# First MLP in units of 512 tokens, statistics in token rows, weights split by TensorE, levels in two halves

### What does this kernel compute?

```python
def _attn_ref(q, k, v, a_re, a_im):
    mag = np.sqrt(a_re * a_re + a_im * a_im)
    scale = np.minimum(mag, 0.999) / (mag + 1e-06)
    a_re_n, a_im_n = (a_re * scale, a_im * scale)
    for t in range(S):
        ar, ai = (a_re_n[:, :, t, :, None], a_im_n[:, :, t, :, None])
        new_re = ar * S_re - ai * S_im
        new_im = ar * S_im + ai * S_re
        kv = np.einsum('bhd,bhe->bhde', k[:, :, t], v[:, :, t])
        S_re, S_im = (new_re + kv, new_im)
        y[:, :, t] = np.einsum('bhd,bhde->bhe', q[:, :, t], S_re)

def _moe_ref(x, w_gate, w_val, w_out, rms_g):
    rms = np.sqrt(np.mean(x * x, axis=-1, keepdims=True) + 1e-06)
    xn = x / rms * rms_g
    g = xn @ w_gate
    silu = g * (1.0 / (1.0 + np.exp(-g)))
    return silu * (xn @ w_val) @ w_out

def _moe2_ref(x, w1, w2, w3, w_out):
    h = np.maximum(np.maximum(x @ w1, x @ w2), x @ w3)
    return h @ w_out
```

### What was edited?

The first MLP works in 6 units of 512 tokens (WIDE), each spread over two periods; a unit begins 2.5 periods behind the first of its two attention units, and its products are dealt out to the slots by SHARES. Gate and value have one bank of PSUM each, the output three. The mean of the squares is taken with the tokens on partitions (products with one column), its root and reciprocal on 128x2 elements, and TensorE spreads the result back to all partitions. The low part of a weight is now built by TensorE (eye times raw, minus eye times high part) and copied by ScalarE, in place of a subtraction on GpSimd; ScalarE waits for each of the three weights by itself. Each level's scaling and each transpose is done for four heads at a time, with semaphores of its own for each half. The steps of the polar form lie in other slots, and the order of some of them is changed.

```diff
+WT = 2 * UT
+WIDE = TOK // WT
+CYCLE = 2 * 26
+GROUP = 3 * KC
...
+SPLITS, at = {}, 0
+for period, slot, count in [(u, n, 1) for u in (0, 1) for n in (*range(4, 12), *range(17, 25))] + [(2, n, 1) for n in range(4, 8)]:
+    SPLITS[period, slot] = (at, count)
+    at += count
...
+SHARES = (8, 7, 3, 7, 10, 5, 7, 9, 3, 7, 6, 7, 2)
+MULT_AFTER = False
+AFTER_GATE, AFTER_VALUE, AFTER_MULT = 0, 1, 1
...
-        pL, pW, pG, pO = psum[:, 0:2, :], psum[:, 2:4, :], psum[:, 4:6, :], psum[:, 6:8, :]
+        pL, pW, pG, pV, pO = psum[:, 0:2, :], psum[:, 2, :], psum[:, 3, :], psum[:, 4, :], psum[:, 5:8, :]
...
-        X, X1 = shared.X[:, 0, :, :], sb("X1", [P, KC, UT])
-        x_hi, x_lo = sb("x_hi", [P, KC, UT], f32r), sb("x_lo", [P, KC, UT], f32r)
-        SG, HR = sb("SG", [P, 2, UT]), sb("HR", [P, 2, UT])
-        h_hi, h_lo = sb("h_hi", [P, 2, UT], f32r), sb("h_lo", [P, 2, UT], f32r)
-        R0, R1, R2 = (X1[:, n, :] for n in range(3))
-        mean = pO[:, 1, UT:2 * UT]
+        X, X1 = shared.X, sb("X1", [P, KC, UT])
+        x_hi, x_lo = sb("x_hi", [P, KC, WT], f32r), sb("x_lo", [P, KC, WT], f32r)
+        SG = sb("SG", [P, 2, WT])
+        h_hi, h_lo = sb("h_hi", [P, 2, WT], f32r), sb("h_lo", [P, 2, WT], f32r)
+        R0, R1, R2 = (sb(n, [P, TPU])[:] for n in ("R0", "R1", "R2"))
+        spread = X1[:, 0, :]
+        mean, scale = pW[:, 0:TPU], pW[:, 0:UT]
...
-        def mlp_step(engine, slot):
...
+        order = [("gate", 0), ("value", 0)] + [(kind, f) for f in range(1, NF) for kind, f in (("gate", f), ("value", f), ("out", f - 1))] + [("out", NF - 1)]
+        products = [(kind, f, n) for kind, f in order for n in range(GROUP)]
+        last_product = {(kind, f): GROUP * at + GROUP - 1 for at, (kind, f) in enumerate(order)}
+
+        shares = [SHARES[(slot + PREP) % 13] for slot in range(CYCLE)]
+        ends = [sum(shares[:slot + 1]) for slot in range(CYCLE)]
+        slot_of_product = [next(slot for slot, end in enumerate(ends) if at * ends[-1] < end * len(products)) for at in range(len(products))]
+
+        def slot_of(product):
+
+
+            return slot_of_product[product]
+
+        def wide_unit(u, slot):
+
+
+            return divmod(u * SLOTS + slot - 2 * SLOTS - PREP, CYCLE)
+
+        def mlp_steps(u, slot):
+
+
+            i, m = wide_unit(u, slot)
+            steps = []
+            for n, at in ((i, m), (i - 1, m + CYCLE)):
+                if 0 <= n < WIDE:
+                    for f in range(NF):
+                        steps += [("silu", n, f)] * (slot_of(last_product["gate", f]) + AFTER_GATE == at)
+                        steps += [("mult", n, f)] * (slot_of(last_product["value", f]) + AFTER_VALUE == at)
+                        steps += [("split", n, f)] * (slot_of(last_product["value", f]) + AFTER_MULT == at)
+                    steps += [("end", n, at - CYCLE - 1)] * (CYCLE < at <= CYCLE + KC)
+            return steps
 
         def periods(part):
 
 
...
+            for u in range(UNITS + 3):
+                part(u, attention=u < UNITS, polar=u < UNITS - 1, norm=1 <= u <= UNITS)
...
-                    for n, raw, hi, lo in split_chunks(u, slot):
-                        if n < len(chunks):
-                            pool.wait_ge(chunk_hi, n + 1)
-                            tt(lo, raw, hi.bitcast(f32), ALU.subtract).then_inc(chunk_lo, 1)
...
+            def normalise(u, slot):
+                if slot == 2:
                     act.wait_ge(x_in, 16 * u + 16)
...
+                    wait(act, norm, NV * u)
+                    nc.scalar.activation(X1[:], X[:, u % 2, :, :], ACT.Square).then_inc(squares, 1)
+                if slot == 6:
                     act.wait_ge(norm, NV * u + 1)
                     nc.scalar.activation(R1, R0, ACT.Sqrt).then_inc(root, 1)
...
+                if slot == 9:
+                    act.wait_ge(newton, 4 * u + 4)
+                    act.wait_ge(mean_ready, u + 1)
+                    for t in range(TPU):
+                        nc.scalar.activation(spread[:, t * P:(t + 1) * P], eye[:], ACT.Copy, scale=R1[:, t:t + 1]).then_inc(spread_done, 1)
+
+            def mlp(u, slot):
+                for step, i, f in mlp_steps(u, slot):
+                    if step == "silu":
+                        act.wait_ge(gate_ready, NF * i + f + 1)
+                        wait(act, hl_done, NF * i + f - 1)
+                        nc.scalar.activation(SG[:, f % 2, :], pG[:], ACT.Silu).then_inc(silu_done, 1)
                     if step == "split":
...
+            def weights(period, slot):
+                for n in split_chunks(period, slot):
+                    raw, hi, lo = chunks[n]
+                    if n % 12 == 0:
+                        act.wait_ge(weights_in[n // 12], 16)
+                    nc.scalar.activation(hi, raw, ACT.Copy).then_inc(chunk_hi, 1)
+                    for m in [n - 1] * (n > 0) + [n] * (n == len(chunks) - 1):
+                        act.wait_ge(chunk_diff, m + 1)
+                        nc.scalar.activation(chunks[m][2], chunk_psum(m), ACT.Copy).then_inc(chunk_lo, 1)
...
-                    dve.wait_ge(lev_ready, LEVELS * g + 1 + l)
-                    if l == 0:
-                        dve.wait_ge(tr_copied, n_tr(g) + 3)
-                    else:
-                        dve.wait_ge(totals, LEVELS * g + l)
-                        dve.wait_ge(scaled, LEVELS * g + l)
-                    qk = scaled_halves(l, sides_needed(g, l))
-                    tt(qk, qk, totals_of_other_half(l, sides_needed(g, l)), ALU.mult).then_inc(scaled, 1)
+                    for part in range(2):
+                        dve.wait_ge(lev_ready, 2 * (LEVELS * g + l) + part + 1)
+                        if l == 0:
+                            dve.wait_ge(tr_copied, n_tr(g) + 5 + part)
+                        else:
+                            dve.wait_ge(totals, LEVELS * g + l)
+                            dve.wait_ge(scaled, 2 * (LEVELS * g + l))
+                        qk = scaled_halves(l, sides_needed(g, l), part)
+                        tt(qk, qk, totals_of_other_half(l, sides_needed(g, l), part), ALU.mult).then_inc(scaled, 1)
...
                 if slot == 10:
...
+                    dve.wait_ge(scale_ready, u + 1)
                     for c in range(KC):
...
+                        stt(X[:, u % 2, c, :], X[:, u % 2, c, :], gain[:, c:c + 1], scale, ALU.mult, ALU.mult).then_inc(norm, 1)
             def mlp(u, slot, after):
...
+                if slot == 11 and after and wide_unit(u, PREP)[1] == 0 and 0 <= wide_unit(u, PREP)[0] < WIDE:
+                    i = wide_unit(u, PREP)[0]
+                    wait(dve, value_ready, NF * i)
+                    for c in range(KC):
+                        dve.wait_ge(xh_done, KC * i + c + 1)
+                        tt(x_lo[:, c, :].rearrange("p (half t) -> p half t", half=2), X[:, :, c, :],
+                           x_hi[:, c, :].bitcast(f32).rearrange("p (half t) -> p half t", half=2), ALU.subtract).then_inc(xl_done, 1)
+                for step, i, f in mlp_steps(u, slot):
+                    if step == "mult" and after == MULT_AFTER:
+                        dve.wait_ge(silu_done, NF * i + f + 1)
+                        dve.wait_ge(value_ready, NF * i + f + 1)
+                        tt(SG[:, f % 2, :], SG[:, f % 2, :], pV[:], ALU.mult).then_inc(h_raw, 1)
                     if step == "split" and after:
...
+                        dve.wait_ge(hh_done, NF * i + f + 1)
+                        wait(dve, out_acc, NF * i + f - 1)
+                        tt(h_lo[:, f % 2, :], SG[:, f % 2, :], h_hi[:, f % 2, :].bitcast(f32), ALU.subtract).then_inc(hl_done, 1)
 
...
+                        part = h // (H // 2)
+                        if h % (H // 2) == 0:
+                            if l == 0:
+                                pe.wait_ge(tr_copied, n_tr(g) + 4)
+                            else:
+                                pe.wait_ge(scaled, 2 * (LEVELS * g + l - 1) + part + 1)
+                                if l == 1:
+                                    pe.wait_ge(tr_copied, n_tr(g) + 5)
+                                else:
+                                    pe.wait_ge(lev_copied, MASKED * g + l - 1)
                         if l == MASKED:
                             m = mm(pL[0:BAND, l % 2, h * BAND:(h + 1) * BAND], KT[:, h, 0:BAND], QT[:, h, BAND:P],
                                    start=True, stop=True)
...
+                        else:
+                            for band in range(2):
+                                cols = slice(band * BAND, (band + 1) * BAND)
+                                m = mm(pL[cols, l % 2, h * HALF:(h + 1) * HALF].rearrange("p (n x) -> p n x", x=x), KT[:, h, cols],
+                                       QT[:, h, cols].rearrange("p (n two x) -> p n two x", two=2, x=x)[:, :, 1, :],
+                                       start=True, stop=True)
+                        if h % (H // 2) == H // 2 - 1:
```

(151 more changed lines are left out.)

352 lines of the change are left out of this document (122 added, 230 removed).

### Where does the old version spend its time?

The page is one execution under the profiler, slowest core; times in us unless marked ns, Lnnn a source line. Parts: engine busy times, 40 slices in busy tenths (PEclk is TensorE's granted clock), DMA queues, the critical chain, the costliest instruction groups (busy, mean ns, idle before and its releaser), DMA issues. The chain is left out here.

```text
span 1374.5 us, 30960 instructions
## 1 busy us (share of the span) xinstructions
PE 1273.3 (93%) x13032; PEld 1158.1 (84%) x13032; DVE 901.9 (66%) x1318; ACT 595.1 (43%) x1082; POOL 161.3 (12%) x210
## 2 busy tenths in 40 slices
PE   0889899999999999999999999999999999999999
PEld 0778788888988888888888888889999788888888
DVE  6676977979697796979879796976544333223222
ACT  2445346465354645545565653544334222122122
POOL 0153411111011111001111110111000000000000
PEclk9989999999999999999999999999999999999999
DMA  4603012120211212011121203001310210111000
GB/s 87 222 21 75 6 26 54 33 62 19 50 33 37 53 38 57 19 43 36 41 53 42 53 19 69 15 13 31 110 39 27 70 46 11 37 46 36 12 23 23
DMA packets 158538, 61.37 MB, mean 45 GB/s; under 512 B 127424, under 2 KB 156480, under 8 KB 158400
## 3 DMA queue, kind: packets, MB, share of 16 engines
q1 hardware_dynamic: 154944, 54.67, 16.1%
q10 hardware_dynamic: 3456, 4.72, 0.9%
HBM read 45.22 MB, written 14.16 MB: 43 GB/s over the span
## 5 line engine op out<-in xcount | busy, mean ns | idle before, releaser
L863 PEld LDWEIGHTS psum<-QK_T 96*64 96x64 f32 x4608 | 153.1, 143 | 75.2 <-DVE QK_T L713 49.3
L863 PE MATMUL psum<-QK_T 96*64 96x32 f32 x4608 | 169.3, 228 | 41.4 <-DVE QK_T L713 41.3
L1113 PE MATMUL psum<-wg_hi,w_hi 128*128 128x512 f32 x648 | 201.0, 391 | 3.2 <-DVE wg_hi L1078 3.2
L1113 PEld LDWEIGHTS psum<-wg_hi,w_hi 128*128 128x128 f32 x648 | 122.3, 189 | 28.6 <-DVE wg_hi L1078 3.4
L1084 DVE TENSOR_TENSOR max<-max,psum 128x512 f32<-128x512 f32 x36 | 24.8, 688 | 176.2 <-ACT max L1047 176.2
L918 PE MATMUL psum<-x_hi,wg_hi 128*128 128x256 f32 x432 | 134.9, 312 | 0.3 <-DVE x_lo L765 0.2
L918 PE MATMUL psum<-x_hi,wv_hi 128*128 128x256 f32 x432 | 131.8, 305 | 0.0
L933 PE MATMUL psum<-h_hi,wo_hi 128*128 128x256 f32 x432 | 127.9, 296 | 1.7 <-DVE h_lo L775 1.4
L1113 PE MATMUL psum<-wg_hi,w_lo 128*128 128x512 f32 x324 | 126.6, 391 | 0.0
L933 PE MATMUL psum<-h_lo,wo_hi 128*128 128x256 f32 x432 | 124.6, 288 | 0.0
L933 PE MATMUL psum<-h_hi,wo_lo 128*128 128x256 f32 x432 | 123.8, 287 | 0.0
(11 more groups left out here) (143 smaller groups left out, 2914.0 us busy)
## 6 DMA issues: line engine op xcount, KB each, us to landing
work<-in_a_re SPq DMA_DIRECT2D x24, 192.0 KB, 3.1
work<-in_a_im SPq DMA_DIRECT2D x24, 192.0 KB, 3.6
work<-in_q SPq DMA_DIRECT2D x24, 192.0 KB, 4.0
work<-in_k SPq DMA_DIRECT2D x24, 192.0 KB, 3.9
work<-in_v SPq DMA_DIRECT2D x24, 192.0 KB, 4.0
y_dram<-Y SPq DMA_DIRECT2D x48, 96.0 KB, 2.1
X<-y_dram SPq DMA_DIRECT2D x12, 384.0 KB, 3.5
x_dram<-X SPq DMA_DIRECT2D x12, 384.0 KB, 2.5
```

The costliest lines, as they stand in the source:

```text
L863: m = mm(pL[cols, l % 2, h * HALF:(h + 1) * HALF].rearrange("p (n x) -> p n x", x=x), KT[:, h, cols], QT[:, h, cols].rearrange("p (n two x ...
L1113: m = mm(pH[:, 3 * (j % 2) + b, :], w, x[:, c, :], start=(n == 0), stop=(n == 3 * KC - 1))
```

### How long did it take before?

| | before |
|---|---|
| time, median of 3 runs (lowest to highest) | 1375.88 us (1371.44 to 1376.84) |
| profiled execution, its own time and its span | 1376.3 us, 1374.5 us |
| PE busy | 1273.3 us (93%) |
| PE weight loads busy | 1158.1 us (84%) |
| VectorE (DVE) busy | 901.9 us (66%) |
| ScalarE (ACT) busy | 595.1 us (43%) |
| GpSimd (POOL) busy | 161.3 us (12%) |
| mean granted TensorE clock | 0.975 |
| first transposes of the attention, start | 42.9 us |
| first product of the first MLP, start | 174.3 us |
| last level's products of the attention, start | 958.1 us |

### What was predicted before the run?

TensorE was taken to set the pace once the first MLP runs. 1375 + 18 (later start) - 33 - 27 - 20 = 1313 us, raised to 1318 for new bank waits; range 1280 to 1365 us.

### Faster or slower?

Change in run time: -0.57%.

| | before | after |
|---|---|---|
| median of 13 runs each (lowest to highest) | 1374.82 us (1370.21 to 1377.42) | 1366.69 us (1357.99 to 1375.06) |
| profiled execution: its time, its span | 1376.3 us, 1374.5 us | 1366.69 us, 1364.9 us |
| PE busy | 1273.3 us | 1287.9 us |
| DVE busy | 901.9 us | 845.4 us |
| mean granted TensorE clock | 0.975 | 0.959 |

The ratio after to before is 0.9943, with a 95% interval of 0.9926 to 0.9959: 0.6% faster, clear of the noise but within the 2% that count as the same here. The gain is 8 us instead of the 57 us of the prediction (1375 to 1318).

The account below looks back on a forecast made before the run.

Parts of the forecast that it names:

- the start at 192 us: First MLP's start: one attention period later, at 60 us a period, predicted near 192 us, 18 us later than before.
- I estimate 60 us a period: Attention periods ahead of the first MLP: 60 us each instead of 88, with split loads and weight differences on TensorE.
- filler products make room: Attention periods before the MLP: TensorE can take the weight differences because its filler products make room; part of 60 us a period.
- The terms behind the start: After the first MLP product: gains of 33 us (attention products), 27 us (512-column products) and 20 us (scaling waits).
- 33 us of attention products: The extra period before the MLP does about 33 us of attention products that no longer stand behind the start.
- 27 us from products of 512 columns: First MLP: 3888 products of 256 columns become 1944 of 512, 467 us become about 440, gain 27 us.
- 20 us of waits: TensorE's 35 us of waits for scaling of QK_T, 140 to 940 us: scaling four heads at a time saves 20 us.
- The strongest way to the other side: Periods without MLP work stay at 88 us; MLP starts near 262 us, kernel about 1385 us; chance of slower 0.12.

### Why the prediction had the direction right and the size wrong

**The main cause.** The change starts the first MLP 2.5 attention periods after the phases instead of 1.5, and a period without MLP products costs 80 us, so the first product comes at 238.8 us instead of 174.3 us. This 64.5 us eats nearly all of the 74 us that the change gains between that point and the second MLP. The prediction put the start at 192 us. From the start on, the kernel takes 1126 us, as the prediction's 1318 less 192. In five runs that changed only the work ahead of the MLP its start moved between 218.9 and 246.9 us, and the rest of the span stayed at 1124 to 1126 us.

**The step that failed: "I estimate 60 us a period".** The periods came out at 80 us. The 60 us were read from VectorE's 104 busy us in the first 153 us and from the wait for the weights, as if the weights and their splitting were what made the old 88 us. But those 153 us hold 43 us ahead of the attention: in the 1.5 periods themselves VectorE was busy for 98.7 of 131 us, 66 us a period, which is already more than 60. With the splits off GpSimd it was busy for 55 us a period (136.8 us from 43 to 239 us), and ScalarE's long wait for the weights did go. Yet with filler and the low parts of the weights both left out, a period still took 71 us (MLP start at 218.9 us, 1346.65 us in all). VectorE alone was busy for 56 us of those 71, and TensorE waited 16.3 us in all for its scaling; 60 us would have asked for VectorE at over 90% through a chain in which it takes turns with TensorE.

That run leaves 27 of the 47 us between 192 and 238.8 us standing. The other 20 us went with filler and splitting on TensorE: "filler products make room" was wrong, because splits and filler stand in program order between one level and the next. In the slots with a split at half clock TensorE had no gap in the 3.75 us from one level to the next. Whether other places for the polar steps on VectorE would shorten the 71 us was not tried.

**The clock is a part of this, and filler did not win it back.** From 43 us to the first MLP product the granted clock was 0.77 in the changed kernel, against 0.92 from 43 us to the first MLP product before. Of the 36 slots with a split 16 ran at half speed (1.2 of 2.4 GHz); there a level took 1.85 us instead of 1.05 us and a whole slot 3.75 us, where one at full speed took 2.06 us. With filler in every early slot the clock was 0.97, and the first MLP product came at 237.9 us, only 1 us earlier: a slot's filler costs 0.99 us at full clock, so the slow slots won 0.8 us each and those that had been at full clock lost 0.6 to 0.9 us. Without any filler in the slots it came at 244.5 us. The Trainium skill's page "TensorE: Matmul & The Clock Gate", in "Part 1: The HAM clock gate", says that "the default state is throttled, and activity releases the throttle". The trace agrees in part: filler in every slot raised the clock to 0.97, but from 60 to 70 us the clock stayed at 0.50 although the records show TensorE busy for all of the 10 us.

How much the low clock costs by itself stays open, but the changed kernel's own trace allows an estimate. One half period with splits in eight slots ran at a granted clock of 0.99 (82.30 to 116.04 us) and took 33.7 us; the next, at 0.76 and with more work for VectorE (29.7 against 24.1 busy us), took 42.3 us. Were all five halves as short as the first of these, the MLP would start at 208 us (39.6 + 5 x 33.7), 67 us a period. By this estimate, which no run shows, the clock accounts for at most about 31 of the 47 us, and the 60 us are missed even then.

**Splitting by TensorE** beat splitting by GpSimd, but was not free. With the low parts subtracted on GpSimd and filler in every early slot, the MLP began at 246.9 us, 9 us later than with the split on TensorE and the same filler, at a clock of 0.81 instead of 0.97. One VectorE operation of 0.96 us then took 5.97 us beside five of GpSimd's subtractions. With zeros in place of the low parts, and the same filler, it began at 228.4 us, 9.5 us earlier. Each is a single run.

**The terms behind the start.** Predicted: 33 us of attention products no longer there, 27 us from products of 512 columns, 20 us of waits, 80 us in all; measured 74 us from the first product of the first MLP to that of the second. The waits were a little larger: TensorE's idle time from the first MLP product to the last level fell from 39 to 14 us. The products were smaller: beside attention work they start every 0.233 us, not 0.225 us, so 1944 of them take 453 us and save 14 us. That leaves some 35 us for the attention products (74 less 25 less 14), which no run measured by themselves. The halves of the levels are worth more than the 20 us: scaling all eight heads at once again costs about 27 us (1393.4 us), 5 us ahead of the start and 21 us behind it. Of those 21 us the waits for the scaling are 8 us more (10.0 against 2.3 us); TensorE's busy time is 11 us more for the same products, at a granted clock of 0.98 against 0.99. That the clock makes these 11 us was not tried by itself.

**The strongest way to the other side**, periods that stay at 88 us because of the chain of levels, named the right place and the right suspect. At 80 us it cost most of the gain and turned no sign.

### What carries over to other kernels?

When a software pipeline starts its heavy stage one period later, price that period by what it takes without the heavy stage, from the chain of its engines and at the clock it will be granted, and subtract only the work that really moves ahead of the start. Here 64.5 us were paid, and by the counts above some 35 us of attention products moved ahead. Filler that keeps TensorE's clock up is not free in program order between dependent steps: measure the slot with and without it. And a trace cut at the start of each stage separates such a loss from the gain that hides it: one point held the whole difference.

### What did the runs show of the hardware that was not expected?

- The clock stayed low while TensorE was busy. After the change, from 60 to 70 us and from 210 to 220 us, the records show it busy for all of the 10 us at a granted clock of 0.50, on level products of 32 and 64 columns and on splits; with four filler products in each slot beside them (eight records) it was granted 0.97 over the whole start.

```profile
60.00:70.00 10.00, 10.00 (x84) 6.82 (x83) 5.28 (x10) 2.29 (x5) 0.00 (x0) 0.50 0.00 0
...
210.00:220.00 10.00, 10.00 (x87) 6.63 (x85) 8.38 (x17) 2.46 (x5) 0.00 (x0) 0.50 0.00 0
```

- With the split on GpSimd, a VectorE operation that began at 56.20 us lasted 5.97 us instead of 0.96 us, 5.0 us longer. GpSimd ran five subtractions beside it, 4.9 us together: VectorE lost about as much as GpSimd worked, through several of its instructions in a row.
- Products of 512 columns start every 0.233 us between attention work (599.79 to 601.89 us) and 0.227 us in the second MLP (1139.64 to 1140.32 us), with the same shapes and at a granted clock of 1.00 in both.
